# Router scores as multiply-and-sum on VectorE, and a gated layer's output weights streamed from DRAM

## The chip, the cores and the metric

The kernel runs on one core of a Trainium2 chip. The core has five engines with queues of their own, each strictly in its order: PE (TensorE, matrix products), DVE (VectorE), ACT (ScalarE), POOL (GpSimd) and SP (SyncE, which here only requests DMA transfers). They wait for one another by semaphores. The metric is the device time of one execution in microseconds; the time before is the median of three runs.

## What is computed

Three stages follow one another. Attention between 512 tokens and 32 state slots, for 8 batches and 8 heads, in both directions, gives 4608 rows of 512 columns. Each row is normalised and goes through a gated layer of width 1536. Then comes a router: each row is scored against one skip column and eight expert columns, and the rows with a positive skip score go through their best expert (512 to 1024 to 512, with relu).

```python
xn = x / rms * rms_g
g = xn @ w_gate
silu = g * (1.0 / (1.0 + np.exp(-g)))
x = silu * (xn @ w_val) @ w_out          # 4608 x 512

skip_score = x @ w_skip                  # the router's nine columns
logits = x @ w_gate8
e_idx = np.argmax(logits, axis=1)
y = probs[e_idx] * (np.maximum(x @ w1[e_idx], 0.0) @ w2[e_idx])
out = np.where(skip_score > 0, x + y, x)
```

## The kernel before

All products are made in three passes over halves: each operand is split into a high and a low half, and high by high, high by low and low by high are summed in PSUM. The halves of `w_gate`, `w_val` and `w_out` lie in `weights_sb`, hi and lo, and stay there for the whole first part: `weight_high` on ScalarE and `weight_low` on VectorE make them once, in block 0, from blocks of 128 x 512 that SP loads into `y`.

The first part is a loop over nine blocks of rows, t = 0 to 8 (`T = B + 1`). Blocks 0 to 7 are the 512 token rows of a batch, four chunks of 128; block 8 is the 256 slot rows of all batches. In a block, twelve steps f run over the width of 1536 in pieces of 128. PE makes `up(t, 0, f)` into `ps_g`, `up(t, 1, f)` into `ps_v`, and one step later `down(t, f - 1)` into `ps_o`, one bank for each chunk. Between PE's products ScalarE takes the sigmoid of `ps_g` (`gate`), VectorE multiplies (`gate`, then `hidden`), ScalarE makes the high half of the hidden piece and VectorE the low one. At the end of a block `rows_out` on ScalarE copies `ps_o` to `y`, SP stores it (`store_rows`), and it stays in `y` until the end of the next block.

Into each block t the attention of batch t + 1 is woven by slots: `slots_after_up` and `slots_after_down` put slots 0 to 19 behind the products, slot 0 behind `down(t, 0)`, slots 2f - 3 and 2f - 2 in step f. Slots 0 to 7 are the eight segments of head group 0, slots 8 to 15 those of group 1, slot 16 the squares of the rows (ScalarE), slot 17 their normalisation (VectorE and POOL). Segment 0 of group 0 is a pair of transposes of `sd` on PE into `ps_a`, which wait for the eight requests of that group (`load_att`: four of `xa`, four of `sd`; then eight more for group 1). At a block's end PE transposes the normalised rows of the next block in four steps (`turn_in`), into `ps_a` and `ps_b`, before and between `down(t, 10)` and `down(t, 11)`.

The router for block t - 1 is in the head of block t (`front`): PE transposes the rows in `y` to `ps_o` (`rows_turned`, L395), VectorE copies them to SBUF (`turned_copies`), PE multiplies them with `wr`, the nine columns (`logits`, L402, nine columns wide), VectorE copies the scores (`route_copies`) and finds the expert (`route_max`, `route_pick`, `route_mask`). PE counts places by two small products (`rank`, L410 and L411) into `ps_a`, and VectorE turns them into `place` (`label`, `rank_totals`, `rank_places`), while ScalarE takes an exponential (`route_exp`), for which it changes its table. POOL scatters the rows by `place` into `sorted_rows`; `rows_out` waits for that before it overwrites `y`. `down(t, 0)` waits until the scores have left `ps_o`.

SP's order in a block is: the loads of the next batch's attention in slot 0, in block 0 the weight blocks, the store of the slot rows in slot 17, and the store of the block's rows at its end. Behind the nine blocks it writes padding (`pad`, eight requests) and loads the experts' weights. The second part, the experts, runs in loops over tiles of 128 sorted rows; the change doesn't touch it.

Of the kernel before, what the change touches and what calls it, by code (L numbers as in the profile page):

```python
# [13 lines left out]
P = 128  # L14
# [8 lines left out]
def build(nc, x, state, w_gate, w_val, w_out, rms_g, w_skip, w_router, w1, w2, out):  # L23
# [29 lines left out]
    NW = 3  # L53
    STRIDE = 5
# [5 lines left out]
    sorted_rows = nc.dram_tensor("sorted_rows", [E * CAP, ROW], F32, kind="Internal").ap()  # L60
    slot_rows = nc.dram_tensor("slot_rows", [B * NS, D], F32, kind="Internal").ap()

    top = ExitStack()
    with top:
# [3 lines left out]
        def sb(stack, name, shape, dt=F32):  # L68
# [27 lines left out]
        weights_sb = sb(top, "weights_sb", [P, 6 * WM + 2 * KD * S], F32R)  # L96
        wg_s, wv_s, wo_s = ([weights_sb[:, (2 * i + h) * WM:(2 * i + h + 1) * WM].rearrange("p (k f) -> p k f", k=k)
                             for h in range(2)] for i, k in enumerate((KD, KD, FC)))
        xt_s = [weights_sb[:, 6 * WM + h * KD * S:6 * WM + (h + 1) * KD * S].rearrange("p (k m) -> p k m", k=KD)
                for h in range(2)]  # L100
        WBUF = 4 * WX
        x_s = [weights_sb[:, 2 * WBUF + h * D:2 * WBUF + (h + 1) * D].rearrange("p (k m) -> p k m", k=KD)
               for h in range(2)]
        assert 2 * WBUF + 2 * D <= 6 * WM + 2 * KD * S and WBUF <= 4 * WM

# [17 lines left out]
        ss = sb(mlp, "ss", [P, CH + 1])  # L123

# [61 lines left out]
        w_hi, w_lo = sem("w_hi"), sem("w_lo")  # L186

# [52 lines left out]
        def rt_steps(t):  # L240
            chunks = [f"{{}}{c}" for c in range(chunks_of(t))]
            return ([n.format("lg") for n in chunks] + ["max", "z", "pr", "win", "pick", "mk", "oh", "ids"]
                    + (["adv"] if t < B else []) + ["sum", "eps", "rec", "p0"] + [n.format("c") for n in chunks]
                    + ["add", "mul", "at", "off", "place"])

        def rt_at(t, step):
            return t * len(rt_steps(0)) + rt_steps(t).index(step) + 1

        blocks = []
        for fb in range(F // BANK):  # L250
            blocks += [(w, t, k, fb) for w, t in ((w_gate, wg_s), (w_val, wv_s)) for k in range(KD)]
            blocks += [(w_out, wo_s, fb * FB + f, 0) for f in range(FB)]

        def blocks_for(which, f):
            return f // FB * (2 * KD + FB) + (KD, 2 * KD, 2 * KD + f % FB + 1)[which]
# [4 lines left out]
        SLOT_OF_SQ, SLOT_OF_NORM = 2 * N_SEG, 2 * N_SEG + 1  # L260
# [13 lines left out]
        def pe_program(pe):  # L274
            def att(n, g, seg, together=False):
# [4 lines left out]
                if seg == 0:  # L280
                    if n and g == 0:
                        pe.wait_ge(xt_lo, k_at(n - 1, KD - 1))
                        if n >= 2:
                            pe.wait_ge(rt, rt_at(n - 2, "place"))
# [113 lines left out]
            def logits(t):  # L398
                for c in range(chunks_of(t)):
                    pe.wait_ge(yt_cp, c_at(t, c))  # L400
# [135 lines left out]
        def act_program(act):  # L536
# [43 lines left out]
            def slot(t, s):  # L580
                if t < B - 1 and s < 2 * N_SEG:
                    att(t + 1, *slot_part(s))
                elif t < B - 1 and s == SLOT_OF_SQ:
                    squares(t + 1)
                elif t == B and s == 2:
                    route_exp(B - 1)
                if t == 0:
                    for b in range(N_FIRST - KD + 2 * s, min(N_FIRST - KD + 2 * s + 2, len(blocks))):
                        weight_high(b)

            def weight_high(b):
                _, s, k, f = blocks[b]
                act.wait_ge(w_ld[b % NW], (b // NW + 1) * 16)
                act.activation(s[0][:, k, f * BANK:(f + 1) * BANK], y[:, b % NW, 0:BANK], ACT.Copy).then_inc(w_hi, 1)

# [34 lines left out]
            def front(t):  # L630
                gate(t, 0)
                hidden(t, 0)
                if 0 < t < B:
                    route_exp(t - 1)
                gate(t, 1)
# [110 lines left out]
        def dve_program(dve):  # L746
# [57 lines left out]
            def slot(t, s):  # L804
                if t < B - 1 and s < 2 * N_SEG:
                    att(t + 1, *slot_part(s))
                elif t < B - 1 and s == SLOT_OF_NORM:
                    normalise(t + 1)
                elif t == B:
                    if s == 0:  # L810
                        route_max(B - 1)
                    elif s == 1:
                        route_pick(B - 1)
                    elif s == 2:
                        route_mask(B - 1)
                    elif s == 3:
                        label(B - 1)
                    elif s == 4:
                        rank_totals(B - 1)
                    elif s == 5:  # L820
                        rank_places(B - 1)
                    elif s == 6:
                        first_regions()
                    elif s == 7:
                        first_turn()
                if t == 0:
                    for b in range(N_FIRST - KD + 2 * s, min(N_FIRST - KD + 2 * s + 2, len(blocks))):
                        weight_low(b)

            def weight_low(b):  # L830
                _, s, k, f = blocks[b]
                hi, lo = (a[:, k, f * BANK:(f + 1) * BANK] for a in s)
# [23 lines left out]
            def turned_copies(t):  # L856
                for c in range(chunks_of(t)):
                    dve.wait_ge(yt_ps, c_at(t, c))
                    dve.tensor_copy(yts[c], ps_o[c][:, :]).then_inc(yt_cp, 1)

# [3 lines left out]
            def route_copies(t):  # L864
                for c in range(chunks_of(t)):
                    dve.wait_ge(lg_ps, c_at(t, c))
                    dve.tensor_copy(lg[:, c, :], ps_o[c][:, 0:1 + E]).then_inc(rt, 1)

            def route_max(t):
                C = chunks_of(t)  # L870
                sc_logits, z = lg[:, 0:C, 1:], rz[:, 0:C, :]
                dve.wait_ge(rt, rt_at(t, f"lg{C - 1}"))
# [66 lines left out]
            def front(t):  # L939
                gate(t, 0)  # L940
                if t:
                    turned_copies(t - 1)
                hidden(t, 0)
                if t:
                    route_copies(t - 1)
                    if t < B:
                        route_max(t - 1)
                        route_pick(t - 1)
                        route_mask(t - 1)
                gate(t, 1)  # L950
                if 0 < t < B:
                    label(t - 1)
                    rank_totals(t - 1)
                    rank_places(t - 1)
# [188 lines left out]
        def pool_program(pool):  # L1143
# [43 lines left out]
            for t in range(B - 1):  # L1187
                if t:
                    scatter_rows(t - 1)
                roots(t + 1)  # L1190
# [47 lines left out]
        def sp_program(sp):  # L1238
# [22 lines left out]

            def slot(t, s):
                if t < B - 1 and s == 0:
# [3 lines left out]
                if t == 0:  # L1267
                    for b in range(N_FIRST - 2 + 2 * s, N_FIRST - 2 + 2 * s + 2):
                        if b < len(blocks):
                            load_block(b)  # L1270
# [15 lines left out]
            for b in range(2 * KD, N_FIRST - 2):  # L1286
                load_block(b)
            for t in range(B):
                for s in range(SLOTS):
                    slot(t, s)  # L1290
                if t == B - 1:
# [3 lines left out]
                                 slot_rows.rearrange("(c p) d -> p c d", p=P)).then_inc(slot8_ld, 16)  # L1295
                store_rows(t)

# [77 lines left out]
```

## Time and profile before

| | |
|---|---|
| median of three runs | 1426.82 us (1425.01 to 1427.94) |
| profiled execution | 1429.77 us |
| its span, first to last instruction | 1427.9 us |
| PE busy in the span | 1368.2 us (96%) |
| VectorE, ScalarE, POOL busy | 576.4 (40%), 454.6 (32%), 88.8 (6%) |
| mean granted clock of PE | 0.973 |
| chain that ended last | PE 89%, DVE 3%, DMA 3% |
| moved by DMA | 84.80 MB, mean 59 GB/s |

The page of the profile gives busy times and the chain of work that ended last, followed back from the end. Other views of the same execution are used below: windows (busy us of each engine in a stretch, with the number of instructions in brackets, then the granted clock PEclk, where 1.00 is 2.4 GHz and 0.50 is 1.2 GHz, the busy share of the DMA engines, and GB/s), timelines (instructions of one engine by their start, with the idle time ahead and what ended it in brackets) and groups by line. L395 is line 395 of the kernel. PE's matmuls overlap, so the time of one is the distance between two starts.

### The profile page before, as it was taken

The page shows a single profiled execution, that of the slowest core. Times are in us where ns is not written, and L with a number is a line of the kernel's source. Part 1 is how long each engine was busy: PE and PEld are TensorE (multiplying, and loading weights), DVE is VectorE, ACT ScalarE, POOL GpSimd, SP SyncE. Part 2 cuts the span into 40 slices and gives each one's busy share as a digit, 9 for nine tenths or more (in the row PEclk, how much of TensorE's full clock was granted, in tenths as well). Part 3 has the DMA queues.
Part 4 walks back from the last instruction along what each step waited for, and adds up shares of the span by engine and source line. Part 5 has one row for each costly group of instructions (what it writes and reads, how often), then busy time and mean ns, then how long its engine had stood idle before and what let it go on. Part 6 is the DMA issues. An engine that isn't in the chain of part 4 may idle for free.

```text
span 1427.9 us, 20350 instructions
## 1 busy us (share of the span) xinstructions
PE 1368.2 (96%) x7088; PEld 1148.5 (80%) x7089; DVE 576.4 (40%) x1150; ACT 454.6 (32%) x748; POOL 88.8 (6%) x119
## 2 busy tenths in 40 slices
PE   5699999999999999999999999999996899999996
PEld 4588888888888888888888888888895688888885
DVE  3465334343333334333423433332345622444524
ACT  2444323332332233233323333311222511422322
POOL 0000010001001000100100000010011011111111
PEclk9899999999999999999999999999997899999998
DMA  2332020020002002000200200000034822524520
GB/s 68 102 94 67 2 62 1 1 63 31 0 6 88 0 1 63 31 0 9 85 1 0 63 30 1 27 21 0 30 120 168 311 65 66 170 81 170 176 74 26
DMA packets 72449, 84.80 MB, mean 59 GB/s; under 512 B 43103, under 2 KB 43103, under 8 KB 72384
## 3 DMA queue, kind: packets, MB, share of 16 engines
q1 hardware_dynamic: 62080, 59.83, 13.4%
q0 software_dynamic: 6560, 17.23, 3.5%
q10 hardware_dynamic: 3744, 6.84, 1.7%
q8 instruction: 45, 0.74, 0.2%
q14 instruction: 20, 0.16, 0.0%
HBM read 57.22 MB, written 30.99 MB: 62 GB/s over the span
## 4 chain that ended last, share of the span: by engine, by line
PE 89%; DVE 3%; DMA 3%; issue 2%; ACT 1%; SPq 1%; ACTq 1%; DVEq 0%; POOL 0%; POOLq 0%
PE ps_g L369 7%; PE ps_g L371 7%; PE ps_g L370 7%; PE ps_v L369 6%; PE ps_v L371 6%; PE ps_v L370 6%; PE ps_o L383 6%; PE ps_o L384 6%; PE ps_o L385 6%; PE ps_o L512 3%; PE ps_o L514 2%; PE ps_o L513 2%; PE ps_o L402 2%; PE ps_b L330 2%; PE ps_b L306 2%
## 5 line engine op out<-in xcount | busy, mean ns | idle before, releaser
L845 DVE TENSOR_TENSOR hraw<-ps_g,hraw 128x512 f32<-128x512 f32 (+1 forms) x108 | 71.5, 662 | 328.0 <-ACT hraw L608 328.0
L369 PE MATMUL ps_g<-weights_sb 128*128 128x512 f32 (+1 forms) x432 | 175.2, 406 | 0.9 <-DVE hraw L845 0.9
L369 PE MATMUL ps_v<-weights_sb 128*128 128x512 f32 (+1 forms) x432 | 171.9, 398 | 0.0
L371 PE MATMUL ps_g<-weights_sb 128*128 128x512 f32 (+1 forms) x432 | 168.4, 390 | 0.0
L370 PE MATMUL ps_g<-weights_sb 128*128 128x512 f32 (+1 forms) x432 | 168.0, 389 | 0.0
L371 PE MATMUL ps_v<-weights_sb 128*128 128x512 f32 (+1 forms) x432 | 164.2, 380 | 0.0
L615 ACT ACTIVATE h_hi<-hraw 128x512 fp32r<-128x512 f32 (+1 forms) x108 | 65.7, 608 | 308.5 <-DVE hraw L851 308.5
L370 PE MATMUL ps_v<-weights_sb 128*128 128x512 f32 (+1 forms) x432 | 163.2, 378 | 0.0
L383 PE MATMUL ps_o<-weights_sb,h_hi 128*128 128x512 f32 x408 | 160.4, 393 | 0.0
L385 PE MATMUL ps_o<-weights_sb,h_lo 128*128 128x512 f32 x408 | 159.0, 390 | 0.0
L384 PE MATMUL ps_o<-weights_sb,h_hi 128*128 128x512 f32 x408 | 158.9, 390 | 0.0
L608 ACT ACTIVATE hraw<-ps_g 128x512 f32<-128x512 f32 (+1 forms) x108 | 61.9, 574 | 269.2 <-PE ps_g L371 269.2
L851 DVE TENSOR_TENSOR hraw<-ps_v,hraw 128x512 f32<-128x512 f32 (+1 forms) x108 | 71.2, 660 | 117.4 <-PE ps_v L371 117.3
L853 DVE TENSOR_TENSOR h_lo<-hraw,h_hi 128x512 fp32r<-128x512 f32 (+1 forms) x108 | 71.6, 663 | 72.8 <-ACT h_hi L615 72.8
L369 PEld LDWEIGHTS ps_g<-weights_sb 128*128 128x128 f32 x432 | 84.5, 196 | 16.9 <-DVE hraw L845 1.3
L371 PEld LDWEIGHTS ps_g<-weights_sb 128*128 128x128 f32 x432 | 84.1, 195 | 17.3
L370 PEld LDWEIGHTS ps_g<-weights_sb 128*128 128x128 f32 x432 | 84.5, 196 | 14.4
L371 PEld LDWEIGHTS ps_v<-weights_sb 128*128 128x128 f32 x432 | 81.3, 188 | 16.5
L370 PEld LDWEIGHTS ps_v<-weights_sb 128*128 128x128 f32 x432 | 81.6, 189 | 13.7
L369 PEld LDWEIGHTS ps_v<-weights_sb 128*128 128x128 f32 x432 | 81.4, 188 | 13.1
L385 PEld LDWEIGHTS ps_o<-weights_sb,h_lo 128*128 128x128 f32 x408 | 76.6, 188 | 16.1
L383 PEld LDWEIGHTS ps_o<-weights_sb,h_hi 128*128 128x128 f32 x408 | 76.7, 188 | 15.4 <-DVE h_lo L853 0.5
(241 smaller groups left out, 2101.6 us busy)
## 6 DMA issues: line engine op xcount, KB each, us to landing
raw_sb<-in_moe_w SPq DMA_DIRECT2D x18, 512.0 KB, 4.9
xa<-in_x SPq DMA_DIRECT2D x64, 128.0 KB, 2.2
out<-y SPq DMA_DIRECT2D x8, 1024.0 KB, 4.7
xr<-sorted_rows ACTq DMA_DIRECT2D x26, 257.0 KB, 2.7
sorted_rows<-xres SPq DMA_DIRECT2D x8, 771.0 KB, 6.5
xres<-sorted_rows POOLq DMA_DIRECT2D x24, 257.0 KB, 3.0
y<-in_moe_w SPq DMA_DIRECT2D x12, 512.0 KB, 7.0
y<-in_moe_w_gate SPq DMA_DIRECT2D x12, 256.0 KB, 2.7
```

The costliest lines, as they stand in the source:

```text
L369: pe.matmul(ps[:, 0:w], whi, xhi, start=(k == 0), stop=False)
L370: pe.matmul(ps[:, 0:w], whi, xlo, start=False, stop=False)
L371: last = pe.matmul(ps[:, 0:w], wlo, xhi, start=False, stop=(k == KD - 1))
L383: pe.matmul(ps_o[c][:, :], hhi, whi, start=(f == 0), stop=False)
L384: pe.matmul(ps_o[c][:, :], hhi, wlo, start=False, stop=False)
L385: last = pe.matmul(ps_o[c][:, :], hlo, whi, start=False, stop=(f == FC - 1))
L512: pe.matmul(ps_y[:, :], ht_s[0][:, f, :], hi, start=(f == 0), stop=False)
L608: act.activation(hraw[:, 0:w], ps_g[:, 0:w], ACT.Sigmoid).then_inc(sig, 1)
L615: act.activation(h_s[0][:, f % 2, 0:w], hraw[:, 0:w], ACT.Copy).then_inc(h_hi_done, 1)
L845: dve.tensor_tensor(hraw[:, 0:w], ps_g[:, 0:w], hraw[:, 0:w], ALU.mult).then_inc(gmul, 1)
L851: dve.tensor_tensor(hraw[:, 0:w], ps_v[:, 0:w], hraw[:, 0:w], ALU.mult).then_inc(hmul, 1)
L853: dve.tensor_tensor(h_s[1][:, f % 2, 0:w], hraw[:, 0:w], h_s[0][:, f % 2, 0:w], ALU.subtract).then_inc(h_lo_done, 1)
```

## The change

The router scores of blocks 0 to 6 are made on VectorE, as 36 instructions per block that multiply a chunk of 128 rows by one router column and sum over the 512 columns (`logit`: nine columns by four chunks). For this the columns lie on all partitions in `wrb`, loaded by broadcast in block 0 (the eight expert columns come transposed, as a further input). The transposes, copies and products of `front` remain for the last two blocks only. `LOGITS_IN_SEG` says how many logits stand in each slot: none in segments 0, 3 and 4, four in 1, 2 and 7, three in 5 and 6. The rest of the router moves to slots 16 (expert), 17 (`rank` on PE) and 18 (`place`), with the exponential behind the squares in slot 16.

The room comes from the output weights: of the twelve pieces of `w_out`, high and low side by side, only four lie in SBUF. In block 0 each is made as before and stored to `wo_split` in DRAM (`store_split`); from block 1 on SP loads a piece when the down product that used its buffer is done (`load_split`), and `down` waits for it. The weight blocks are loaded and split in another order, in which pieces of `w_out` stand between those of `w_gate` and `w_val`. `roots` on POOL comes ahead of the scatter, and x_s gets buffers of its own.

```diff
 def rt_steps(t):
     chunks = [f"{{}}{c}" for c in range(chunks_of(t))]
-    return ([n.format("lg") for n in chunks] + ["max", "z", "pr", "win", "pick", "mk", "oh", "ids"]
+    return ([n.format("lg") for n in chunks if t >= B - 1] + ["max", "z", "pr", "win", "pick", "mk", "oh", "ids"]
...
+SLOT_OF_SQ, SLOT_OF_NORM, SLOT_OF_PLACES = 2 * N_SEG, 2 * N_SEG + 1, 2 * N_SEG + 2
+LOGITS_IN_SEG = (0, 4, 4, 0, 0, 3, 3, 4)
...
 # PE
 def slot(t, s):
     if t < B - 1 and s < 2 * N_SEG:
         att(t + 1, *slot_part(s))
+    elif 0 < t < B and s == SLOT_OF_NORM:
+        if t < B - 1:
+            pe.wait_ge(att_act[G - 1], at_act(t + 1, "xr1"))
+        rank(t - 1)
...
 def down(t, f):
     if t == 0:
         pe.wait_ge(w_lo, blocks_for(2, f))
+    else:
+        pe.wait_ge(wo_ld[f % NWO], wo_loads(t, f) * 16)
     pe.wait_ge(h_lo_done, f_at(t, f))
-    whi, wlo = (a[:, f, :] for a in wo_s)
-    if f == 0 and t:
+    whi, wlo = (a[f % NWO] for a in wo_s)
+    if f == 0 and t == B:
         pe.wait_ge(rt, rt_at(t - 1, f"lg{CH - 1}"))
+    elif f == 0 and t:
+        pe.wait_ge(y_cp, c_at(t - 1, CH - 1))
...
 def front(t):
     up(t, 0, 0)
-    if t:
+    if t == B:
         rows_turned(t - 1)
     up(t, 1, 0)
-    if t:
+    if t == B:
         logits(t - 1)
     up(t, 0, 1)
-    if 0 < t < B:
-        rank(t - 1)
...
 # ScalarE, slot
-    elif t < B - 1 and s == SLOT_OF_SQ:
-        squares(t + 1)
+    elif s == SLOT_OF_SQ and t < B:
+        if t < B - 1:
+            squares(t + 1)
+        if t:
+            route_exp(t - 1)
...
 # VectorE, slot
+    if 0 < t < B:
+        if s < 2 * N_SEG:
+            g, seg = slot_part(s)
+            first = g * sum(LOGITS_IN_SEG) + sum(LOGITS_IN_SEG[:seg])
+            for i in range(first, first + LOGITS_IN_SEG[seg]):
+                logit(t - 1, i // CH, i % CH)
+        elif s == SLOT_OF_SQ:
+            route_max(t - 1)
+            route_pick(t - 1)
+            route_mask(t - 1)
+        elif s == SLOT_OF_PLACES:
+            label(t - 1)
+            rank_totals(t - 1)
+            rank_places(t - 1)
...
+def logit(t, e, c):
+    dve.wait_ge(y_cp, c_at(t, c))
...
+    dve.scalar_tensor_tensor(out=product[:, n % 2, :], in0=y[:, c, 0:D], scalar=1.0, in1=wrb[:, e, :],
+                             op0=ALU.mult, op1=ALU.mult,
+                             accum_out=lg[:, c, e:e + 1]).then_inc(logit_done, 1)
...
 # SP
+def load_split(t, f):
+    if f < NWO:
+        sp.wait_ge(o_done, o_at(t - 1, f + FC - NWO, CH - 1 if f == NWO - 1 else 0))
+    else:
+        sp.wait_ge(o_done, o_at(t, f - NWO))
...
 def slot(t, s):
+    if t and s % 2 == 0 and s // 2 + NWO < FC:
+        load_split(t, s // 2 + NWO)
+    if t < B and s % 2 == 0 and s // 2 + NWO >= FC:
+        load_split(t + 1, s // 2 + NWO - FC)
     if t < B - 1 and s == 0:
         load_att(t + 1)
...
+    for f in range(SLOTS // 2 + NWO - FC, NWO):
+        load_split(t + 1, f)
     store_rows(t)
```

On the SP queue, from the end of block 1 into block 2, stood before: the store of the slot rows (`slot_rows`), the store of the block's rows, and the loads of the next batch (`xa`, `sd`, in brackets the semaphores waited for).

```order
L1260 DMA slot_rows<-sr 32x512 [waits att_nrm]
L1274 DMA out<-y 128x4x512 [waits y_cp]
L1246 DMA xa<-in_x 128x4x64 [waits att_pe1,att_pe0]
L1248 DMA sd<-in_state 32x64
L1246 DMA xa<-in_x 128x4x64
```

The same place now, with the pieces of `w_out` (`weights_sb<-wo_split`):

```order
L1354 DMA weights_sb<-wo_split 128x1024 [waits o_done]
L1335 DMA slot_rows<-sr 32x512 [waits att_nrm]
L1354 DMA weights_sb<-wo_split 128x1024 [waits o_done] x3
L1376 DMA out<-y 128x4x512 [waits y_cp]
L1354 DMA weights_sb<-wo_split 128x1024 [waits o_done]
L1321 DMA xa<-in_x 128x4x64 [waits att_pe1,att_pe0]
L1323 DMA sd<-in_state 32x64
```

Between the store of the block's rows and the first load of `xa` there is now a request that waits for `o_done`, the end of a down product; the one directly ahead of `xa` is piece 4, which waits for the end of `down(t, 0)`.

On VectorE, the steps f = 1 and 2 of block 1 were before (`hraw` by L845 is the gate, by L851 the product with `ps_v`, `h_lo` the low half, `xat` attention's segment 0):

```order
L845 TENSOR_TENSOR hraw<-ps_g,hraw 128x512 [waits sig]
L851 TENSOR_TENSOR hraw<-ps_v,hraw 128x512 [waits gmul,v_done]
L853 TENSOR_TENSOR h_lo<-hraw,h_hi 128x512 [waits h_hi_done]
L845 TENSOR_TENSOR hraw<-ps_g,hraw 128x512 [waits sig]
L761 TENSOR_REDUCE st_t<-ps_a 128x1 [waits att_pe0]
```

and are now, in block 2:

```order
L814 COPY xat<-ps_b 128x512 [waits att_pe0]
L914 TENSOR_TENSOR hraw<-ps_g,hraw 128x512 [waits sig]
L937 SCALAR_TENSOR_TENSOR product,lg<-y,wrb 128x512 [waits logit_done,y_cp] x4
L920 TENSOR_TENSOR hraw<-ps_v,hraw 128x512 [waits gmul,v_done]
L922 TENSOR_TENSOR h_lo<-hraw,h_hi 128x512 [waits h_hi_done]
L937 SCALAR_TENSOR_TENSOR product,lg<-y,wrb 128x512 [waits logit_done,y_cp] x4
L914 TENSOR_TENSOR hraw<-ps_g,hraw 128x512 [waits sig]
L817 TENSOR_REDUCE st_t<-ps_a 128x1 [waits att_pe0]
```

Eight multiply-and-sum instructions have come between, four behind the gate and four behind the low half.

## Rows read from the trace of the kernel before

**Rows 1.** Windows, one row block: PE, PEld, DVE, ACT, POOL busy; PEclk, DMA.

```profile
302.30:426.30 124.00, 124.00 (x657) 104.08 (x656) 48.40 (x105) 40.31 (x68) 5.54 (x6) 0.99 0.09 27
```

**Rows 2.** Timeline of PE, head of block 1: start us, length us, instruction.

```profile
181.04 1.91 PE L395 MATMUL ps_o<-ident,y 128*128 128x128 f32 x16
...
182.70 0.48 PE L369 MATMUL ps_v<-weights_sb 128*128 128x512 f32 x1
...
185.52 1.85 PE L402 MATMUL ps_o<-wr,soft 128*128 128x9 f32 x16
...
189.01 0.47 PE L369 MATMUL ps_g<-weights_sb 128*128 128x512 f32 x1
```

**Rows 3.** Windows, PE alone, heads of blocks 1 to 7: one, sum.

```profile
678.67:692.68 14.01, 14.01 (x90) 1.00 0.51 128
...
sum 110.88, PE 110.88; mean PE 15.84
```

**Rows 4.** Windows, PE alone: a long wait, behind it, behind block 1's logits.

```profile
42.70:52.40 9.70, 0.03 (x1) 0.72 0.08 27
52.40:60.50 8.10, 7.19 (x25) 0.50 0.34 108
190.40:193.50 3.10, 3.10 (x11) 0.50 0.07 16
```

**Rows 5.** Timeline of SP's requests at the program's start, and PE's first transpose.

```profile
1.66 0.44 SPq L1246 DMA_DIRECT2D xa<-in_x  x1
...
5.18 0.50 SPq L1248 DMA_DIRECT2D sd<-in_state  x1
...
7.41 0.66 PE L290 MATMUL ps_a<-ident,sd 128*128 128x128 f32 x2 [7.41 <-DMA sd<-in_state]
```

**Rows 6.** Timeline of SP's requests at the head of block 1.

```profile
179.13 0.41 SPq L1274 DMA_DIRECT2D out<-y  x1
...
184.51 0.50 SPq L1248 DMA_DIRECT2D sd<-in_state  x1
```

**Rows 7.** Groups by line and shape, VectorE: count, busy us, mean ns, idle before.

```profile
L853 DVE TENSOR_TENSOR h_lo<-hraw,h_hi 128x512 fp32r<-128x512 f32 x96 | 66.5, 693 | 67.0 <-ACT h_hi L615 67.0
...
L839 DVE SCALAR_TENSOR_TENSOR weights_sb<-ps_a,gain,weights_sb 128x512 fp32r<-128x512 f32 x16 | 12.0, 748 | 11.3 <-ACT weights_sb L601 11.3
...
L1060 DVE SCALAR_TENSOR_TENSOR tab_r<-tf,tr 128x43 int32<-128x43 f32 x1 | 0.2, 203 | 0.0
...
L1069 DVE TENSOR_TENSOR tf<-tk 128x42 f32<-128x42 f32 x1 | 0.2, 203 | 0.0
...
L1102 DVE TENSOR_TENSOR weights_sb<-raw_sb,weights_sb 128x1024 f32 x12 | 14.0, 1221 | 10.9 <-ACT weights_sb L705 10.9
```

**Rows 8.** Timeline of VectorE, block 1, around slots 1 and 2; idle in brackets.

```profile
206.20 0.69 DVE L851 TENSOR_TENSOR hraw<-ps_v,hraw 128x512 f32<-128x512 f32 x1 [1.89 <-PE ps_v L371]
...
214.11 0.69 DVE L845 TENSOR_TENSOR hraw<-ps_g,hraw 128x512 f32<-128x512 f32 x1 [5.83 <-ACT hraw L608]
```

**Rows 9.** Timelines of ScalarE, VectorE, PE: router chain, slots 16 to 18.

```profile
187.10 1.28 ACT L628 ACT_TABLE_LOAD   x1
...
189.84 0.23 ACT L628 ACTIVATE re_<-rz 128x32 f32<-128x32 f32 x1 [1.47 <-DVE rz L875]
...
284.41 0.60 ACT L608 ACTIVATE hraw<-ps_g 128x512 f32<-128x512 f32 x1 [0.45 <-PE ps_g L371]
...
194.65 0.16 DVE L900 CAST y<-row_id 128x4 int32<-128x4 f32 x1
...
197.50 0.16 DVE L937 TENSOR_TENSOR place<-r 128x4 uint32<-128x4 f32 x1
...
290.96 0.69 DVE L853 TENSOR_TENSOR h_lo<-hraw,h_hi 128x512 fp32r<-128x512 f32 x1 [0.70 <-ACT h_hi L615]
...
295.10 0.60 PE L354 MATMUL ps_a<-ident,xn 128*128 128x128 f32 x4
```

**Rows 10.** DMA issues: count, KB each, median us to landing.

```profile
xn<-slot_rows SPq DMA_DIRECT2D x1, 512.0 KB, 5.8
```

More of the change, by code:

```diff
@@ L123, in build @@
         ss = sb(mlp, "ss", [P, CH + 1])
+        wrb = sb(mlp, "wrb", [P, 1 + E, D])
+        product = sb(mlp, "product", [P, 2, D])
         early = ExitStack()
@@ L186, in build @@
         w_hi, w_lo = sem("w_hi"), sem("w_lo")
+        wo_st = [sem(f"wo_st{i}") for i in range(NWO)]
+        wo_ld = [sem(f"wo_ld{i}") for i in range(NWO)]
+        wrb_ld = sem("wrb_ld")
+        logit_done = sem("logit_done")
         att_ld = [sem(f"att_ld{g}") for g in range(G)]
@@ L246, in rt_at @@
         def rt_at(t, step):
[L247 to L252, printed above, removed]
-        def blocks_for(which, f):
-            return f // FB * (2 * KD + FB) + (KD, 2 * KD, 2 * KD + f % FB + 1)[which]
+            return sum(len(rt_steps(i)) for i in range(t)) + rt_steps(t).index(step) + 1
@@ new lines, in up_blocks, with down_block @@
+        def up_blocks(fb):
+            return [(w, t, k, fb) for w, t in ((w_gate, wg_s), (w_val, wv_s)) for k in range(KD)]
+        def down_block(f):
+            return (w_out, wo_s, f, 0)
+        blocks = up_blocks(0) + [down_block(f) for f in range(FB)]
+        split_by = []
+        later = up_blocks(1) + up_blocks(2)
+        assert F // BANK == 3
+        for s_ in range(20):
+            f_next = (s_ + 3) // 2
+            if s_ >= 5 and s_ % 2 and f_next < FC:
+                blocks.append(down_block(f_next))
+            elif later:
+                blocks += later[:2]
+                later = later[2:]
+            split_by.append(len(blocks))
@@ new lines, in build, with split_into @@
+        assert len(blocks) == 2 * KD * F // BANK + FC and not later
+        def blocks_for(which, f):
+            if which == 2:
+                return [w is w_out and k == f for w, _, k, _ in blocks].index(True) + 1
+            w_ = (w_gate, w_val)[which]
+            return [w is w_ and (k, fb) == (KD - 1, f // FB) for w, _, k, fb in blocks].index(True) + 1
+        def split_into(b):
+            w, s, k, f = blocks[b]
+            if w is w_out:
+                return [a[k % NWO] for a in s]
+            return [a[:, k, f * BANK:(f + 1) * BANK] for a in s]
@@ L257, in build, with blocks_in, blocks_ahead @@
+        def blocks_in(s):
+            return range(split_by[s - 1] if s else N_FIRST - KD, split_by[s])
+        def blocks_ahead(s):
+            return range(min(split_by[s - 1] if s else N_FIRST - KD, len(blocks) - 2) + 2,
+                         min(split_by[s] + 2, len(blocks)))
         N_SEG = 8
@@ L587, in slot @@
                 if t == 0:
-                    for b in range(N_FIRST - KD + 2 * s, min(N_FIRST - KD + 2 * s + 2, len(blocks))):
+                    for b in blocks_in(s):
                         weight_high(b)
             def weight_high(b):
-                _, s, k, f = blocks[b]
+                hi, _ = split_into(b)
                 act.wait_ge(w_ld[b % NW], (b // NW + 1) * 16)
-                act.activation(s[0][:, k, f * BANK:(f + 1) * BANK], y[:, b % NW, 0:BANK], ACT.Copy).then_inc(w_hi, 1)
+                if blocks[b][0] is w_out and blocks[b][2] >= NWO:
+                    act.wait_ge(o_done, o_at(0, blocks[b][2] - NWO))
+                    act.wait_ge(wo_st[blocks[b][2] % NWO], blocks[b][2] // NWO * 16)
+                act.activation(hi, y[:, b % NW, 0:BANK], ACT.Copy).then_inc(w_hi, 1)
             def split_in(t, k):
@@ L1267, in slot @@
                 if t == 0:
-                    for b in range(N_FIRST - 2 + 2 * s, N_FIRST - 2 + 2 * s + 2):
-                        if b < len(blocks):
-                            load_block(b)
+                    for b in blocks_in(s):
+                        if blocks[b][0] is w_out:
+                            store_split(b)
+                    for b in blocks_ahead(s):
+                        load_block(b)
+                    if s == 3:
+                        load_router_rows()
             def store_rows(t):
@@ L1285, in sp_program @@
             store_slots(0)
-            for b in range(2 * KD, N_FIRST - 2):
+            for b in range(2 * KD, N_FIRST - KD + 2):
                 load_block(b)
+            for b in range(2 * KD, N_FIRST - KD):
+                store_split(b)
             for t in range(B):
@@ L1295, in sp_program @@
                                  slot_rows.rearrange("(c p) d -> p c d", p=P)).then_inc(slot8_ld, 16)
+                for f in range(SLOTS // 2 + NWO - FC, NWO):
+                    load_split(t + 1, f)
                 store_rows(t)
+            for s in range(SLOTS):
+                slot(B, s)
             def store_slot_rows():
@@ L1368 @@
         args.append(nc.dram_tensor(f"in_{name}", a.shape, mybir.dt.from_np(a.dtype), kind="ExternalInput").ap())
+    a = np.ascontiguousarray(inputs['moe2_w_gate'].T)
+    arrays["in_router_rows"] = a
+    args.append(nc.dram_tensor("in_router_rows", a.shape, mybir.dt.from_np(a.dtype), kind="ExternalInput").ap())
     B, H, S, DH = inputs['x'].shape
```

77 lines of the change are left out of this document (45 added, 32 removed).

## The prediction

> **What bounds the kernel now.** I read the busy times by stretch first. In a full row block PE is busy for all of its 124.00 us and VectorE for 48.40 us [rows 1], so whatever leaves PE shortens the block, and whatever makes PE wait lengthens it; VectorE has time to give. Then PE by start time at the head of a block, where the work that the change removes stands: 16 transposes of y, 16 products with the router columns [rows 2]. Then the same heads with the granted clock [rows 3]: at full clock a head takes 14.01 us, the seven heads together 110.88 us. The difference is clock: after the router products of block 1 PE ran for 3.1 us at a clock of 0.50, that is at the 1.2 GHz level [rows 4]. Last, the SP queue at the head of a block [rows 6], because the change puts waits into it, and the squeeze at the end of a block [rows 9].
>
> **What leaves PE.** The transposes hold PE from 181.04 to 182.70, 1.66 us, the router products from 185.52 to 189.01, 3.49 us [rows 2]. They go from the heads of blocks 1 to 7 (row blocks 0 to 6): 7 x 5.15 = 36.1 us. The head of block 8 keeps them. The ranking pair moves to slot 17 and costs the same there. With the router products gone, PE streams full matmuls through the head, so the clock losses should go too: 110.88 - 7 x 14.01 = 12.8 us [rows 3]. Together -48.9 us. All of it is on the path, since PE doesn't wait in the blocks [rows 1].
>
> **The attention inputs come late.** This is the largest cost. Until now SP requests the inputs of the next batch's attention right after the store of the block's rows and far ahead of PE's slot 0. Now request L1354 for w_out piece 4 stands ahead of these 16 requests, and it waits for o_done of the block's first down product. That product is what PE does directly before slot 0, whose first transpose waits for the eight requests of group 0. So PE stands still from the end of the product until they have landed. From the first request to PE's first transpose it was 7.41 - 1.66 = 5.75 us at the start of the program, with nothing ahead in the queue [rows 5]. Ahead of it come one more request, 0.5 us (the distance from 179.13 to the next request, the store being of the same kind) and some 0.3 us until the last matmul has ended and SP has seen it, my own estimate for a part that no row shows. That is 6.5 us as the low end. The high end: behind the 1 MB store the eighth request was issued at 184.51, 5.4 us after the store [rows 6], and with no store it landed and was used 7.41 - 5.18 = 2.2 us after its issue [rows 5]: 7.6, with the 0.3 us 7.9 us. The piece ahead has 512 KB, half of that store, so I take 6.9. Six blocks have it (1 to 6; block 0 has no piece to load first, block 7 no attention): 6 x 6.9 = 41.4 us. Nothing hides it: PE has no other work in its order, and the requests can't be issued earlier, whatever the DMA queues do.
>
> **The clock after that wait.** After a wait of 9.7 us, in which the granted clock fell (0.72 over the wait), PE ran 8.1 us at 0.50 [rows 4]. A wait of 6.9 us is shorter but of the same kind, and after the router products, which didn't even leave PE idle, it was 3.1 us. Half speed for 3.1 to 8.1 us costs 1.5 to 4 us; the short end is a single stretch at the low level. If the clock doesn't fall it costs 0. I take 2.2 us, nearer the short stretch: 6 x 2.2 = 13.2 us.
>
> **The ranking comes late in the block.** The router chain now runs in slots 16 to 18, and PE may write the transposes of the next block into ps_a only when `place` is done. On ScalarE the exponential with its two table loads (2 x 1.28 + 0.23 = 2.79 us) now stands between the squares and the sigmoid of f = 10, where 0.45 us were idle: that sigmoid comes 2.34 us later, and so does everything behind it on VectorE up to h_lo of f = 10, which ended at 291.65 and will end at 293.99 by this trace's clock. Then the label and place chain, from 194.65 to 197.66, 3.01 us: 297.0. PE would be at the transposes at 295.10 plus the ranking pair, which I put at the 0.60 us of the four small transposes there: 295.7 [rows 9]. A wait of 1.3 us, in six blocks: 7.8 us (ends: 0 if the chain gains a little, 2 us each if the logits push it). Block 7 has neither squares nor normalisation and doesn't wait.
>
> **The logits on VectorE.** 36 multiply-and-sum instructions of 128x512 per block. No row of before has this form with a sum, so its price lies between the plain two-input pass in SBUF, 0.69 us, and a pass over twice as many elements, 1.22 us; the nearest, a three-input pass of that shape, has 0.75 us [rows 7]. I take 0.75, 36 x 0.75 = 27 us per block. Where they stand VectorE was idle: 1.89 us before the product with ps_v and 5.83 us before the next gate, around slots 1 and 2 [rows 8], which take eight of them, 6.0 us of the 7.7. So they cost nothing, as long as one takes less than 7.72 / 8 = 0.96 us. The Trainium skill speaks against that: "Vector Engine (DVE) Microarchitecture Reference", section "Points that are easy to get wrong", says that this kind of instruction with two SBUF sources that aren't bf16 runs at half throughput, because both read ports are taken and none is left for the accumulator. By the trace it isn't so without a sum: over 43 elements it takes 203 ns and a plain two-input pass over 42 also 203 [rows 7]; no run here shows it with one. It is a rival below.
>
> **The rest.** The streamed pieces are requested four f steps ahead, about 40 us before their use (four twelfths of the 124 us of a block [rows 1]), and cost PE nothing. The load of the slot rows for block 8 now stands behind o_done of f = 9 in block 7; it takes 5.8 us [rows 10], with the request ahead about 7, while PE has two up products left, 2 x 2.82 = 5.6 us (one stands between 182.70 and 185.52 [rows 2]): 1.5 to 2.5 us once. The stores of the halves and the 2.3 MB of router columns in block 0, and the padding requests, which now wait for block 8's pieces, may add 0 to 4 us. I take 3 us for all of this.
>
> **Sum.** -48.9 + 41.4 + 13.2 + 7.8 + 3 = +16.5 us. The profiled execution took 1429.77 us (its span 1427.9), 2.95 us more than the median of 1426.82. So 1446.3 in that execution, and 1443 as a median. The difference is one of large terms, so the ends are far apart: with 6.5 us a wait, 1.5 us of clock, no late ranking and 0 for the rest it is -48.9 + 39 + 9 = -1 us; with 7.9, 4, 2 and 6.5 it is -48.9 + 47.4 + 24 + 12 + 6.5 = +41 us. Not all terms will lie at one end: 1431 to 1460.
>
> **Rivals.** *A summing pass takes about 1.2 us.* Then slots 1 and 2 need eight of them, 9.8 us, against 7.7 us, and slots 9 and 10 the same: 2 x 2.1 = 4.2 us per block, and some 1 us more where PE waits for the attention steps queued behind them. 7 x 5.2 = 36 us on top: 1479. The skill's page (above) speaks for it, by the trace only the form without a sum against it. It decides from 0.96 us on.
>
> *Faster: the clock holds.* The wait at slot 0 can't be less than about 6.2 us, but if the granted clock doesn't fall over it, and the ranking arrives in time, then -48.9 + 6 x 6.2 + 0 + 0 + 2 = -9.7 us: 1417. It decides from 7.8 us of wait and clock together in each block, with the ranking in time: less than that is a gain (48.9 less 2, by six). Rows 4 speak against it: both the long wait and the router products were followed by a low clock.
>
> *The streaming isn't hidden.* If a piece landed later than its four f steps, PE would wait at each down product; with 1 us each for 12 pieces in 8 blocks that is +96 us, 1539. Against it: a transfer of the same 512 KB landed in 5.8 us [rows 10] of the 40.
>
> **How the numbers follow.** Forecast (late inputs, cheap logits) 0.76, its own range 1431 to 1460; slow summing pass 0.13; faster by the clock 0.09; streaming not hidden 0.02. The range leaves out the last two and the upper half of the second: 1431 to 1472. A measurement here tells 0.2%, 2.9 us, from no change: faster than 1424.0 in the last but one rival, 0.09; within 2.9 us at the low end of the forecast, 0.05; slower 0.86.
>
> **What would show it.** In the profile after: the list of waits must have PE's transposes of sd waiting on the DMA of in_state or in_x about 6.9 us, six times, with a clock near 0.5 behind each; no PE instruction with 9 columns in blocks 1 to 7; heads of 8.2 us at full clock; a PE wait of about 1.3 us at the transposes of xn; summing passes near 0.75 us; no PE wait for pieces of w_out. If PE waits less than 6 us per block at slot 0, or the clock stays up behind it, the forecast is too slow; if a summing pass has 1.2 us, too fast.

## The result

The changed kernel (below also called after) takes 1453.0 us (median of 4 runs, 1450.4 to 1459.3), the kernel before 1426.6 beside it: a ratio of 1.019 [1.016, 1.023], 26.4 us slower. The forecast was 1443, between 1431 and 1472. The two profiled executions are 1429.77 and 1450.41 us, 20.6 us apart, less than the medians: the profiled one of after is the shortest of its four, and that of before lies 3 us above the median.

Two lines of the page of after: busy us of each engine with its share of the span (1448.8 us) and instructions, and the bytes moved.

```profile
PE 1328.9 (92%) x6752; PEld 1105.4 (76%) x6753; DVE 707.5 (49%) x1598; ACT 453.0 (31%) x748; POOL 90.3 (6%) x119
...
DMA packets 88295, 143.83 MB, mean 99 GB/s; under 512 B 44863, under 2 KB 44863, under 8 KB 88096
```

PE is busy 39.3 us less than before (1368.2) in a span that is 20.9 us longer, so 60 us of new waiting stand in it. The DMA engines move 143.83 MB, 59 MB more. The list of PE's waits of after (for whom, us in all, times, longest):

```profile
PE ps_a L336 <- DMA sd<-in_state: 45.5, 7, 7.4
PE ps_a L524 <- DMA xr<-sorted_rows: 15.5, 2, 14.8
PE ps_g L419 <- DVE hraw L914: 10.8, 6, 2.2
...
PE ps_a L404 <- DVE place L1020: 8.2, 6, 1.4
```

In the kernel before PE didn't wait in blocks 1 to 7; there the list had one wait of 7.4 us on `sd` (at the program's start, also in the 45.5 here), 0.9 us on the gate, in block 0, and on `xr`, at the start of the second part:

```profile
PE ps_a L472 <- DMA xr<-sorted_rows: 13.4, 2, 11.1
```

New are thus 45.5 - 7.4 = 38.1 us on attention's inputs in six blocks, 8.2 us on `place` in the same six, and some 10 us on a gate in five. Records of products nine columns wide are 48 where they were 272, so the router has left the heads as the change says.

**The wait at slot 0.** SP's queue at the head of block 1, to be held against [rows 5] and [rows 6]: the piece of w_out, the first request of group 0, the eighth.

```profile
188.32 0.32 SPq L1354 DMA_DIRECT2D weights_sb<-wo_split  x1
188.73 0.39 SPq L1321 DMA_DIRECT2D xa<-in_x  x1
...
192.20 0.50 SPq L1323 DMA_DIRECT2D sd<-in_state  x1
```

PE's last product ended at 188.29, the piece is requested at 188.32, the eighth request follows 3.88 us later, and PE goes on 2.5 us behind it:

```profile
194.72 0.66 PE L336 MATMUL ps_a<-ident,sd 128*128 128x128 f32 x2 [6.43 <-DMA sd<-in_state]
```

The windows of PE over that wait, the stretch behind it and the next (us, PE busy, granted clock, DMA share, GB/s) answer to [rows 4]:

```profile
188.29:194.72 6.43, 0.00 (x1) 0.90 0.81 189
194.72:200.30 5.58, 5.58 (x17) 0.50 0.35 78
200.30:202.00 1.70, 1.70 (x11) 1.00 0.00 0
```

**The end of a block.** ScalarE in slot 16 of block 2: the exponential with its two table loads, and only then the sigmoid of f = 10.

```profile
408.92 1.28 ACT L686 ACT_TABLE_LOAD   x1
410.21 0.23 ACT L686 ACTIVATE re_<-rz 128x32 f32<-128x32 f32 x1
410.46 1.28 ACT L666 ACT_TABLE_LOAD   x1
411.75 0.60 ACT L666 ACTIVATE hraw<-ps_g 128x512 f32<-128x512 f32 x1
```

PE's two waits that follow from it, at the end of block 2 and the head of block 3:

```profile
422.06 0.63 PE L404 MATMUL ps_a<-ident,xn 128*128 128x128 f32 x4 [1.39 <-DVE place L1020]
...
437.16 0.50 PE L419 MATMUL ps_g<-weights_sb 128*128 128x512 f32 x1 [2.18 <-DVE hraw L914]
```

The second was in no step of the prediction. The chain of waits shows what lies between (start, us, what was waited for; the two lines of PE and VectorE at the end are the gate that PE waits for):

```profile
421.75 0.17 DVE place L1020
...
427.12 6.64 DMA sorted_rows<-y,place
...
434.32 1.57 ACT y L681 x3
435.89 0.50 ACT hraw L666
...
436.42 0.70 DVE hraw L914
...
437.16 0.50 PE ps_g L419
```

`place` is ready at 421.9; the last of four scatters is issued at 427.12 and takes 6.64 us to land; the copies of the rows on ScalarE (`rows_out`) wait for it, since they overwrite `y`; behind them on ScalarE stands the sigmoid of f = 0 of the next block, behind that the gate, and PE's third product needs the gate. In the kernel before the scatter was requested at the head and had the whole block.

**The logits.** VectorE in block 1 (start, us, instruction) and the groups by line:

```profile
202.19 0.68 DVE L937 SCALAR_TENSOR_TENSOR product<-y,wrb 128x512 f32<-128x512 f32 x1
...
202.79 0.69 DVE L937 SCALAR_TENSOR_TENSOR product<-y,wrb 128x512 f32<-128x512 f32 x1
...
203.41 0.69 DVE L937 SCALAR_TENSOR_TENSOR product<-y,wrb 128x512 f32<-128x512 f32 x1
```

```profile
L937 DVE SCALAR_TENSOR_TENSOR product<-y,wrb 128x512 f32<-128x512 f32 x252 | 159.1, 684 | 0.0
...
L937 DVE DVE_READ_ACCUMULATOR product<-y,wrb 128x1 f32 x252 | 20.5, 81 | 0.0
```

A multiply-and-sum is recorded with 684 ns and a read of the sum with 81 ns, but one starts 0.61 us behind the other, since a pass begins before the one ahead has ended. No PE wait in slots 1, 2, 9 or 10 is in the list.

**The streams.** The pieces land in 3.6 us, and PE waits for none; the slot rows for block 8, 5.8 us before [rows 10], land in 4.4:

```profile
weights_sb<-wo_split SPq DMA_DIRECT2D x96, 512.0 KB, 3.6
...
xn<-slot_rows SPq DMA_DIRECT2D x1, 512.0 KB, 4.4
```

### The profile page after: what moved, and what is told of

Read it like the earlier page. It is cut to its first block, busy times and chain, and to the rows that moved or that the text cites. A ratio compares the mean times of both kernels' runs of the same rounds, so it can differ in the third digit from the quotient of the medians.

```text
span 1448.8 us, 20602 instructions
## 1 busy us (share of the span) xinstructions
PE 1328.9 (92%) x6752; PEld 1105.4 (76%) x6753; DVE 707.5 (49%) x1598; ACT 453.0 (31%) x748; POOL 90.3 (6%) x119
## 2 busy tenths in 40 slices
DMA packets 88295, 143.83 MB, mean 99 GB/s; under 512 B 44863, under 2 KB 44863, under 8 KB 88096
## 4 chain that ended last, share of the span: by engine, by line
PE 72%; DMA 7%; DVE 6%; ACT 5%; issue 4%; SPq 3%; POOL 2%; ACTq 1%; DVEq 0%; POOLq 0%
PE ps_g L419 6%; PE ps_g L421 5%; PE ps_g L420 5%; PE ps_v L419 5%; PE ps_v L421 5%; PE ps_v L420 5%; PE ps_o L439 5%; PE ps_o L437 5%; PE ps_o L438 5%; DMA sorted_rows<-y,place 3%; PE ps_o L564 3%; PE ps_o L566 2%; PE ps_o L565 2%; PE ps_b L376 2%; PE ps_b L352 2%
## 5 line engine op out<-in xcount | busy, mean ns | idle before, releaser
L419 PE MATMUL ps_g<-weights_sb 128*128 128x512 f32 (+1 forms) x432 | 175.8, 407 | 10.8 <-DVE hraw L914 10.8
L937 DVE SCALAR_TENSOR_TENSOR product<-y,wrb 128x512 f32<-128x512 f32 x252 | 159.1, 684 | 0.0
L420 PEld LDWEIGHTS ps_v<-weights_sb 128*128 128x128 f32 x432 | 81.7, 189 | 13.7
```

What stands on the lines that cost most here:

```text
L419: pe.matmul(ps[:, 0:w], whi, xhi, start=(k == 0), stop=False)
L420: pe.matmul(ps[:, 0:w], whi, xlo, start=False, stop=False)
L937: dve.scalar_tensor_tensor(out=product[:, n % 2, :], in0=y[:, c, 0:D], scalar=1.0, in1=wrb[:, e, :], op0=ALU.mult, op1=ALU.mult, accum_out ...
```

## The experiments

**e1: attention's requests first.**

```diff
 def slot(t, s):            # SP
+    if t < B - 1 and s == 0:
+        load_att(t + 1)
     if t and s % 2 == 0 and s // 2 + NWO < FC:
         load_split(t, s // 2 + NWO)
...
-    if t < B - 1 and s == 0:
-        load_att(t + 1)
```

> The changed kernel with one edit: on the SP queue the requests for the next batch's attention stand ahead of the one for w_out piece 4 in slot 0. Theory (order of the queue): the six waits of PE at slot 0, 38.1 us in the profile after, and the low clock behind them, 14.2 us, go; 1453 - 52 = 1401 us (1397 to 1408), with the waits on `place` (8.2 us) and at the head of a block (about 10 us) still there. Rival (traffic): the inputs land late because 48 MB of pieces share the DMA engines with them; then a wait of over 3 us stays at slot 0, and the time stays above 1425 us.

Measured: 1408.5 us, 0.986 [0.982, 0.990] of the kernel before, 44.5 us less than the change by the medians, and half a microsecond above the expected range. Its waits:

```profile
PE ps_g L419 <- DVE hraw L914: 12.1, 6, 2.2
...
PE ps_a L404 <- DVE place L1020: 8.3, 6, 1.4
PE ps_a L336 <- DMA sd<-in_state: 7.3, 1, 7.3
```

The six waits are gone (7.3 us is the start), while the streams still run, so the order of the queue made them and not the traffic. The gain is smaller than 52 us in part because of a new loss: behind three of its five waits of 2 us at the head of a block PE ran some 3.4 us at half clock, which costs 5.1 us in all, and after has none of these. The windows behind two such waits, one with that loss and one without:

```profile
543.20:547.20 4.00, 4.00 (x12) 0.58 1.05 297
...
788.20:792.20 4.00, 4.00 (x18) 1.00 1.01 294
```

**e2: the exponential behind the sigmoid.**

```diff
 def slot(t, s):            # ScalarE
-    elif s == SLOT_OF_SQ and t < B:
-        if t < B - 1:
-            squares(t + 1)
-        if t:
-            route_exp(t - 1)
+    elif t < B - 1 and s == SLOT_OF_SQ:
+        squares(t + 1)
+    elif 0 < t < B and s == SLOT_OF_NORM:
+        route_exp(t - 1)
```

> The changed kernel with one edit: ScalarE takes the router's exponential, with its two table loads, in slot 17, behind the sigmoid of f = 10, and not ahead of it in slot 16. Theory (the ranking is late because the exponential stands ahead of that sigmoid): VectorE's chain and `place` come 2.3 us earlier, PE's wait on `place`, 8.2 us in six blocks, goes, and so does the wait of 1.8 to 2.2 us at the head of five blocks, where the sigmoid of f = 0 stands behind the copies of the rows, which wait for the scatter: 1453 - 8.2 - 9.7 = 1435 us. Rival (the scatter is slow by itself, its transfers share the engines with three pieces of w_out): the waits at the head stay, 1445 us.

Measured: 1439.2 us, 1.010 [1.008, 1.012], 13.8 us less than the change, between the two.

```profile
PE ps_a L336 <- DMA sd<-in_state: 45.9, 7, 7.3
...
PE ps_g L419 <- DVE hraw L913: 4.8, 5, 1.7
```

No wait on `place` is left, but 4.8 of the 10.8 us on the gate are: the chain is early enough for PE's transposes, but the scatter at the end of block 2 still lands up to 7.4 us after its request (7.7 in e3_both; 4.0 at the most in block 2 of the kernel before), and `rows_out` is late behind it. Both sides were partly right; that the pieces of w_out beside it make the scatter slow was not tested by itself.

**e3: both edits.**

> Both edits: attention's requests ahead of piece 4, and the exponential in slot 17. Theory: the two are independent, 1453 - 52 - 18 = 1383 us (1378 to 1392), 3% faster than the kernel before. Rival: what one edit gives the other takes (with PE no longer waiting at slot 0 the logits or the ranking become late): over 1395 us.

Measured: 1388.6 us, 0.973 [0.970, 0.976]; as e3_again on another chip, 1388.8, 0.972 [0.968, 0.975]. Within the range, 2.7% faster than the kernel before: neither edit takes back what the other gives, and the change is a gain once both losses are out.

> e3_both once more, for comparison on the same chip with the three kernels beside it: ratio to the kernel before as measured there, 0.970 to 0.976.

**e4: the wait alone, in the kernel before.**

```diff
 def slot(t, s):            # SP, kernel before
     if t < B - 1 and s == 0:
+        if t:
+            sp.wait_ge(o_done, o_at(t, 0))
         load_att(t + 1)
```

> The kernel before with one wait added: SP requests the next batch's attention only when the first down product of the block is done, as the piece ahead of it makes it in the changed kernel; router, weights and all else as before. Theory: PE waits about 6.1 us (eight requests and the landing, no piece ahead) at slot 0 of six blocks, and runs some 4.4 us at half clock behind each, 2.2 us: 1427 + 6 x 8.3 = 1477 us (1470 to 1482). Rival (the wait needs the streamed pieces on the queue to be that long): under 1455 us.

Measured: 1483.9 us, 1.041 [1.038, 1.043], 59 us more than before by the medians, over the upper end by 2 us. Neither the new router nor the streams are needed for the wait. In the profiled executions the time from the store of block 0's rows to that of block 7's is 57.6 us longer than before (909.6 against 852.0): the waits are 49.0 us (56.4 in the list less the start's 7.4), and the clock, summed over windows of 1 us in these blocks, takes 8.1 us more (21.8 against 13.7). A wait is longer than in after, 8.2 us in the mean, and blocks 1 and 2 show where the two differ. The first request in block 1, then who waits for `sd` and the landing times there:

```profile
199.15 0.38 SPq L1246 DMA_DIRECT2D xa<-in_x  x1
...
  PE ps_a L290: 5.7, 1
...
DMA to landing us min/median/max: 1.9/2.0/2.4
```

The same in block 2, with POOL's first scatter of that block ahead:

```profile
328.99 1.05 POOL L1156 DMA_INDIRECT sorted_rows<-y,place  x1 [33.55 <-DVE place L937]
...
329.81 0.39 SPq L1246 DMA_DIRECT2D xa<-in_x  x1
...
  PE ps_a L290: 9.2, 1
...
DMA to landing us min/median/max: 2.7/3.8/5.3
```

In block 2 the scatter of 512 rows (1.05 MB) begins with the loads, they land in 3.8 us and not 2.0, and PE waits 9.2 us (8.3 to 8.8 in the four blocks behind); in block 1, where the scatter moves 0.00 MB, 5.7 us. In the changed kernel the scatter is at the block's end, away from the loads.

**e5: the streaming alone.** The router of the kernel before, on PE in the heads, with all else as in e1 (edit not shown; it takes back the router's part of the diff).

> The streaming half of the change alone: eight of the twelve pieces of w_out reside in DRAM and are streamed, the weight blocks in the new order, attention's requests ahead of piece 4; the router is the one of the kernel before, on PE in the heads. Theory (the transfers cost PE nothing, the gain is the router's alone): as the kernel before, 1425 us, or up to 5 us more for the padding that waits for block 8's pieces (1422 to 1434), so that the router's move is worth 36 to 45 us beside e3_both. Rival (traffic): the streaming itself costs, over 1440 us, and the router's move is worth the more.

Measured: 1435.1 us beside 1432.1 of the kernel before: 1.002 [1.000, 1.003], a difference at the limit of what can be told. So 96 streamed pieces of 512 KB cost some 3 us by the medians, under 5 by the interval, and the gain of e3 is the router's. No wait for a piece is in its list; the longest on `xr` is 15.5 us, where before had 11.1, with the padding behind block 8's pieces. PE's busy time in e3_both, e3_again and e5_stream_only, in this order (with its share of the span and instructions):

```profile
PE 1320.0 (95%) x6752; PEld 1102.3 (79%) x6753; DVE 707.2 (51%) x1598; ACT 452.5 (33%) x748; POOL 88.0 (6%) x119
...
PE 1315.8 (95%) x6752; PEld 1098.3 (79%) x6753; DVE 707.3 (51%) x1598; ACT 452.8 (33%) x748; POOL 88.0 (6%) x119
...
PE 1371.5 (96%) x7088; PEld 1152.3 (80%) x7089; DVE 576.6 (40%) x1150; ACT 454.6 (32%) x748; POOL 87.7 (6%) x119
```

The difference, 51.5 and 55.7 us, is what leaves PE with the router, its clock losses with it; against the kernel before (1368.2) it is 48.2 and 52.4.

**e6 and e11: room for the logits.**

```diff
-LOGITS_IN_SEG = (0, 4, 4, 0, 0, 3, 3, 4)
+LOGITS_IN_SEG = (0, 6, 6, 0, 0, 1, 1, 4)   # e6_bunched
+LOGITS_IN_SEG = (0, 8, 8, 0, 0, 0, 0, 2)   # e11_eight
```

> e3_both with the 18 logits of each half spread 0, 6, 6, 0, 0, 1, 1, 4 over the slots, not 0, 4, 4, 0, 0, 3, 3, 4. Theory (the idle time read in the rows of before is all that VectorE has there): twelve logits around slots 1 and 2 take 12 x 0.765 = 9.2 us where 7.7 us were idle, PE waits 1.5 us for a gate, twice in each of seven blocks, 21 us: 1410 us (1401 to 1418). Rival (a late gate is covered by the products that PE has in hand): no change from e3_both, 1385 to 1393 us.

> e3_both with 0, 8, 8, 0, 0, 0, 0, 2 logits in the slots of each half. By the starts in e6_bunched a logit holds VectorE 0.61 us, so twelve took 7.4 us and fitted into the 7.7 us that were idle; sixteen take 9.8 us, as much as the eight passes of 1.2 us of the prediction's rival would have taken. Theory (7.7 us are the limit): PE waits some 2 us twice in each of seven blocks, 29 us more than e3_again. Rival (a late gate is covered by products that PE has in hand): no change within 4 us.

Measured: e6 1389.5 us, 0.971 [0.970, 0.973], no change from e3; e11 1400.6 us, 0.980 [0.976, 0.983], 11.8 us more than e3_again. VectorE in slot 1 of e6 (start, us): the first and the last of six logits, and the product with `ps_v` behind them.

```profile
312.10 0.68 DVE L936 SCALAR_TENSOR_TENSOR product<-y,wrb 128x512 f32<-128x512 f32 x1
...
315.15 0.69 DVE L936 SCALAR_TENSOR_TENSOR product<-y,wrb 128x512 f32<-128x512 f32 x1
...
315.77 0.69 DVE L919 TENSOR_TENSOR hraw<-ps_v,hraw 128x512 f32<-128x512 f32 x1
```

Six start within 3.05 us and hold VectorE 3.67, so twelve take 7.3 us, not the 9.2 that I wrote: the price was too high, and the run says nothing about the limit of 7.7 us. Sixteen, 9.8 us, are over it. But PE's waits in e11 are not those on a gate:

```profile
PE ps_a L370 <- DVE soft L838: 7.2, 14, 1.8
PE ps_b L364 <- DVE soft L829: 5.4, 13, 2.2
PE ps_g L419 <- DVE hraw L913: 5.1, 7, 2.2
```

In e3_again the first two had 2.5 and 2.2 us, so they grew by 8 us, two waits of 0.27 to 0.41 us in each of 12 halves: attention's steps queue behind the logits on VectorE. The gate's delay is covered, as the rival had it, and a half loses 0.7 us in these waits, a third of the 2 us that I expected. The 11.8 us lie between the theory's 29 and the rival's 4; where the other 4 us went isn't shown.

**e7 to e10: what is left.** e7 moves the padding of the sorted rows ahead of three pieces of block 8; e8 adds the sigmoid of the next block's f = 0 ahead of `rows_out`; e9 is e8 with the padding two by two; e10 is e3 with e8's edit alone.

```diff
 # ScalarE, end of block t; front(t) then leaves its first gate out for t > 0
         split_in(t + 1, k)
+    gate(t + 1, 0)
 rows_out(t)
...
 # SP, block 8, e9
 for s in range(SLOTS):
     slot(B, s)
+    if s in (8, 10, 12, 14):
+        write_pads(s - 8, s - 6)
```

> e3_both with the eight padding requests in slot 9 of block 8, ahead of the last three of its pieces on the SP queue. Theory (the wait on the first sorted rows, 14.3 us in e3_both and 11.1 us before, is longer because the padding stands behind block 8's pieces and the last scatter waits for it): 3 us less, 1385.5 us (1382 to 1388). Rival (the scatter of block 8 is late by itself): no change.

> e7_pads with one more edit: ScalarE takes the sigmoid of f = 0 of the next block ahead of the copies of the rows, which wait for the scatter. Theory (the waits at the heads, 4.2 us in five blocks in e3_both, stand only behind that order): they go, and with them the low clock that follows some of them: 4 to 6 us less than e7_pads, 1381 us (1377 to 1384). Rival (the copies then come too late for the first down product or the requests behind the store): no gain or a loss.

> e8_gate_first with the padding requests two by two behind the pieces f = 8 to 11 of block 8, not all eight ahead of the last three. Theory (in e7_pads and e8_gate_first the 6 MB of padding delayed a piece, PE waited 4.7 and 5.4 us for it and then ran at half clock for some 5 us): that wait goes, the wait on the first sorted rows stays near 11 us: 7 us less than e8_gate_first, a ratio of 0.964 to 0.967 to the kernel before. Rival (two pads ahead of a piece delay it too): a wait on a piece of w_out stays, 0.968 to 0.972.

> e3_both with the sigmoid of f = 0 ahead of the copies of the rows, the padding where it was. Theory: the waits at the heads, 4.2 us in e3_both, go: 4 to 5 us less than e3_again. Rival (the copies and what stands behind them come later and give it back): the same as e3_again.

Measured, as ratios to the kernel before: e7 0.973 [0.972, 0.975], e8 0.970 [0.967, 0.972], e9 0.967 [0.963, 0.970], e10 0.968 [0.964, 0.971], with e3 between 0.972 and 0.973. e7 (1392.0 us, expected 1382 to 1388) and e8 (1387.7, expected 1377 to 1384) missed their ranges. e7 took 3 us from the wait on the first sorted rows, as expected, and gave them back at a piece of w_out that the 6 MB of padding delayed:

```profile
PE ps_a L524 <- DMA xr<-sorted_rows: 15.1, 2, 11.2
...
PE ps_o L437 <- DMA weights_sb<-wo_split: 4.7, 1, 4.7
```

In e9 that second wait is gone and the first stays short:

```profile
PE ps_a L524 <- DMA xr<-sorted_rows: 13.8, 2, 11.0
```

Between 160 and 950 us PE's list of waits has no line in e8 and one of 0.2 us in e9, where e3_again has 3.4 us on the gate. The order has a small price: since the rows are copied later, PE waits 1.0 us for them at the head of block 8 in e8, e9 and e10, and not in e3_again. e9, at 1381.0 us beside 1430.9, is the fastest, 3.3% under the kernel before. e9's step from e3_again is 7.8 us by the medians, and all four of its runs (1378.2 to 1385.2) lie below all four of e3_again (1387.3 to 1390.4); e10's step is 4.6 us, but its runs (1382.1 to 1389.1) overlap with those, so there the trace shows the waits gone, and the time only points the same way.

## Why the prediction was right, and where it wasn't

The sign, the range and the main mechanism held; the likeliest time was 10 us too low. One missing step has that size, 9.7 us; the other terms were off by up to some 4 us, in both directions, so that nothing else shows in the sum is in part luck.

- **What leaves PE** (forecast 48.9 us): PE's busy time fell by 48.2 and 52.4 us in e3, right. The clock losses in blocks 1 to 7 were 13.7 us before, and e3 has none between 160 and 950 us.
- **The inputs come late** (41.4 us, 6.9 each): 38.1 us, 6.4 each, shown by e1, which takes it away, and e4, which puts it in alone. The term was high by 8%: the eighth request came 3.9 us behind the piece, not 5.4 as behind the store, so 6.5, the low end, was the better row. Of the 0.3 us in it that no row showed, after has about 0.2: the last product starts at 187.90, products follow one another by 0.23, and the piece is requested at 188.32.
- **The clock behind it** (13.2 us): PE ran 4 to 5.6 us at 0.50 behind each of the six waits. Summed over windows of 1 us (PE's busy time times what the clock lacked of 1.00) that is 14.2 us, 2.4 each where 2.2 was taken (1.7 each, 10.2 us, behind the same waits in e2). A low clock behind the wait was the right choice against the rival that the clock holds.
- **The ranking is late** (7.8 us): 8.2 us on `place`, 1.37 each where 1.3 was worked out; e2 takes it away.
- **The step that failed** is the same one, read on. I followed `place` to PE's transposes and stopped there. But the scatter waits for `place` too, `rows_out` waits for the scatter, and the sigmoid of the next block stands behind it: 9.7 us in five blocks (10.8 less a wait of 1.1 in block 0, where before had 0.9), forecast 0. After block 1 the wait is missing, where the scatter moves 0.00 MB and `rows_out` begins at 302.98. e2 halves the wait and e8 ends it by order alone.
- **The logits cost nothing** held, at 0.61 us a pass by the starts and not 0.75. The Trainium skill, "Vector Engine (DVE) Microarchitecture Reference", section "Points that are easy to get wrong", has such a pass at half throughput; the trace does not show it: 684 ns, as the plain two-input pass of that shape (693 ns [rows 7]). The rival of the slow pass was priced too high as well: e11 loads VectorE as much as it would have around slots 1 and 2 and 9 and 10 (9.8 us for 16 logits, against 9.8 for eight passes of 1.22), and loses 12 us, not 36. Its point, 0.96 us a pass, was that where a gate is late, and a late gate was covered.
- **The streaming is hidden**: no wait for a piece in after, and e5 is 3 us from the kernel before, not 96. The rival had its small chance rightly.
- **The rest** (3 us): the slot rows came in time (0, forecast 1.5 to 2.5); the padding, which now waits for block 8's pieces, lengthened the first wait on sorted rows from 11.1 to 14.8 us, 3.7, and e7 and e9 take that back; the second shrank by 1.6, so that 2.1 are left.

With the first term as forecast and the others as measured, -48.9 + 38.1 + 14.2 + 8.2 + 9.7 + 2.1 = +23.4 us, against 26.4 by the medians; with the first term of the two runs of e3 it is +24.1 and +19.9. The pair of profiled executions differs by 20.6, in part because block 0 was 3.8 us shorter in that execution of after (its rows were stored at 175.35, before at 179.13). That isn't the change's: e2 and e3, with the same block 0, have 179.11 and 178.95, and e4, with the block 0 of the kernel before, 177.12. The 3 us between the sum and the medians are no more than executions differ by.

## What to carry to other kernels

A request that waits, put ahead of others in a queue, gives its wait to all behind it: list for each moved request what it waits for and who needs the next ones, as the 52 us of waits and low clock here came from the place of one line. Follow a result that becomes late to every reader, also the one that only waits to overwrite the buffer, and then along the queue behind that reader. Where a change moves work off the busy engine and costs more than it gains, look for the order before the idea: two small moves turned 1.9% slower into 2.7% faster.

## What the runs showed beside that

The loads of `sd` (8 KB) landed in 2.0 us by the median without, and in 3.8 us with a scatter of 1.05 MB beside them (e4, blocks 1 and 2), and the scatters at the block's end, with three pieces of w_out beside them, took up to 6.9 us in after and 7.7 in e3_both, against 3.1 to 4.3 at the head of blocks 2 to 4 of the kernel before. Passes on VectorE that follow one another overlap, so that the distance of their starts (0.61 us) is their price, not their length (0.68). A wait of about 2 us at the head of a block was followed by a low clock in three of five cases in e1 and in none of five in after; what decides it stays open.
